# The gates' product ahead of attention's scores in each step of a fused attention and MoE kernel

## The edit

In each step TensorE makes the gates' product ahead of attention's diagonal or scores. ScalarE takes `a` and then `ab` ahead of `Rpad`'s copy (before: `a` behind it, and `ab` late in the step), while attention still runs. VectorE makes `ab` ahead of the level's scaling. The order in which each engine does the rest stays.

```diff
 # ScalarE
+                if n >= 0:
+                    copy_a(n)
+                    if u < U:
+                        take_ab(n)
                 if u < U and k >= 1:
                     pad(u, k - 1)
-                if n >= 0:
-                    copy_a(n)
                 ...
                     if k == 3:
-                        if n >= 0:
+                        if n >= 0 and u == U:
                             take_ab(n)
                         copy_last_y(u - 1)
                         copy_y(u - 1)
                 ...
                 if n >= 0:
-                    if not (1 <= u <= U and k == 3):
+                    if u >= U and not (u == U and k == 3):
                         take_ab(n)
 # VectorE
+                if n >= 0:
+                    make_ab(n)
                 if u < U:
                     if k == 0:
                         set_near(u)
                     else:
                         level(u, k - 1)
-                if n >= 0:
-                    make_ab(n)
 # TensorE
+                if 0 <= n + 1 < SLICES:
+                    go_up(n + 1)
                 if u < U:
                     if k == 0:
                         diag(u)
                 ...
                 for i in turns_in(s):
                     turn_w3(i)
-                if 0 <= n + 1 < SLICES:
-                    go_up(n + 1)
                 if 1 <= u <= U:
                     if k == 0:
                         turn_keys(u - 1)
```

## The computation

```python
def _attn_ref(r, k, v, w, u):            # (B, H, S, D) = (4, 8, 768, 48)
    for t in range(S):
        kt, vt, rt, wt = (k[:, :, t], v[:, :, t], r[:, :, t], w[:, :, t])
        cur = np.einsum('bhd,bhe->bhde', u[None] * kt, vt)
        y[:, :, t] = np.einsum('bhd,bhde->bhe', rt, state + cur)
        state = wt[:, :, :, None] * state + np.einsum('bhd,bhe->bhde', kt, vt)

def _moe_ref(x, w1, w2, w3, w_out):      # 3072 tokens, 384 -> 1024 -> 384
    h = (x @ w1) * (x @ w2) @ w3
    return h @ w_out

def _moe2_ref(x, w_gate, w1, w2):        # 8 experts, weights P from Sinkhorn
    for e in range(E):
        out += P[:, e:e + 1] * (np.maximum(x @ w1[e], 0.0) @ w2[e])
```

## Baseline

| what | value |
|---|---|
| median of three | 2032.05 us |
| the profiled execution's own time | 2033.01 us |
| its span | 2031.2 us |
| PE (TensorE) busy | 1992.4 us, 98% |
| DVE (VectorE) busy | 1359.3 us, 67% |
| ACT (ScalarE) busy | 792.2 us, 39% |
| POOL (GpSimd) busy | 599.4 us, 30% |
| granted TensorE clock | 1.0 |
| chain that ended last | PE 90%, DVE 5%, issue 2% |
| 300 to 350 us: PE, DVE, ACT busy | 49.85, 36.96, 25.93 us |

### Its profile

The page is one execution under the profiler, slowest core; times in us unless marked ns, Lnnn a source line. Parts: engine busy times, 40 slices in busy tenths (PEclk is TensorE's granted clock), DMA queues, the critical chain, the costliest instruction groups (busy, mean ns, idle before and its releaser), DMA issues.

```text
span 2031.2 us, 40259 instructions
## 1 busy us (share of the span) xinstructions
PE 1992.4 (98%) x16048; PEld 1666.3 (82%) x16048; DVE 1359.3 (67%) x2123; ACT 792.2 (39%) x1454; POOL 599.4 (30%) x873
## 2 busy tenths in 40 slices
PE   7899999999999999999999999999999999999999
PEld 4699999999877778777878888888877888888887
DVE  4677777773686777787696556665677655566656
ACT  4545555553434333333343333333334333333332
POOL 2466776770574677670030000000020000000000
PEclk9999999999999999999999999999999999999999
DMA  9543443330266677775534444344444344444442
GB/s 222 106 124 100 117 124 109 111 98 27 101 242 233 230 254 259 249 253 184 175 126 145 163 150 164 125 168 138 160 143 135 133 158 165 146 156 136 162 138 94
DMA packets 118521, 316.11 MB, mean 156 GB/s; under 512 B 11856, under 2 KB 45552, under 8 KB 118336
## 3 DMA queue, kind: packets, MB, share of 16 engines
q1 hardware_dynamic: 102432, 259.07, 39.4%
q0 software_dynamic: 14944, 53.68, 7.6%
q10 hardware_dynamic: 960, 0.79, 0.2%
HBM read 239.87 MB, written 71.27 MB: 153 GB/s over the span
## 4 chain that ended last, share of the span: by engine, by line
PE 90%; DVE 5%; issue 2%; ACT 1%; DMA 1%; SPq 0%; POOL 0%; DVEq 0%; ACTq 0%
PE ps L1604 23%; PE ps L1605 23%; PE ps L1606 22%; PE ps L1408 5%; PE ps L1409 4%; PE ps L1410 4%; PE ps L1481 2%; PE ps L1431 2%; PE ps L1520 1%; PE ps L1522 1%; DVE xs_lo L1106 1%; DVE tb L1331 1%; DVE h_lo L1299 1%; DVE tb L1294 1%; PE ps L1503 1%
## 5 line engine op out<-in xcount | busy, mean ns | idle before, releaser
L1021 ACT ACTIVATE h_hi<-tb 128x512 fp32r<-128x512 f32 x378 | 238.9, 632 | 609.3 <-DVE tb L1331 571.9
L1604 PE MATMUL ps<-h_hi,w 128*128 128x512 f32 x1152 | 452.7, 393 | 0.9 <-DVE h_lo L1299 0.8
L1605 PE MATMUL ps<-h_lo,w 128*128 128x512 f32 x1152 | 452.6, 393 | 0.0
L1606 PE MATMUL ps<-h_hi,w 128*128 128x512 f32 x1152 | 449.2, 390 | 0.0
L821 ACT ACTIVATE tb<-ps 128x512 f32<-128x512 f32 x378 | 225.1, 596 | 342.6 <-PE ps L1606 334.3
L1299 DVE SCALAR_TENSOR_TENSOR h_lo<-tb,h_hi 128x512 fp32r<-128x512 f32 x382 | 274.5, 745 | 84.0 <-ACT h_hi L1021 81.0
L1294 DVE TENSOR_TENSOR tb<-ps,tb 128x512 f32<-128x512 f32 x252 | 173.1, 687 | 177.6 <-PE ps L1606 177.1
L1290 DVE TENSOR_TENSOR tb<-tb,ps 128x512 f32<-128x512 f32 x252 | 172.2, 685 | 173.4 <-PE ps L1606 173.2
L1331 DVE SCALAR_TENSOR_TENSOR tb<-tb,Pb 128x512 f32<-128x512 f32 x348 | 258.7, 743 | 25.0 <-DVE tb L1294 0.9
L1604 PEld LDWEIGHTS ps<-h_hi,w 128*128 128x128 f32 x1152 | 216.3, 188 | 52.9 <-issue 4.1
L1606 PEld LDWEIGHTS ps<-h_hi,w 128*128 128x128 f32 x1152 | 216.3, 188 | 47.9
(11 more groups left out here) (158 smaller groups left out, 3274.7 us busy)
## 6 DMA issues: line engine op xcount, KB each, us to landing
early<-w_rows SPq DMA_DIRECT2D x63, 1024.0 KB, 5.4
late<-w_rows SPq DMA_DIRECT2D x63, 896.0 KB, 5.1
w<-w_rows SPq DMA_DIRECT2D x128, 384.0 KB, 4.3
w_rows<-batch POOLq DMA_DIRECT2D x105, 384.0 KB, 3.5
w_rows<-w SPq DMA_DIRECT2D x64, 384.0 KB, 3.1
Pb<-p_rows SPq DMA_DIRECT2D x24, 512.0 KB, 6.0
w_raw<-w POOLq DMA_DIRECT2D x16, 576.0 KB, 5.9
w_raw<-w SPq DMA_DIRECT2D x16, 576.0 KB, 6.1
```

The lines of the kernel that those rows point to most:

```text
L1021: nc.scalar.activation(h_hi[:, slot_of(G, b), :], tb[:, t_of(G, b), :], ACT.Relu).then_inc(h_hi_made, 1)
L1604: mm(o, w_hi, x_hi, start=start, stop=False, skip_group_check=True)
L1605: mm(o, w_hi, x_lo, start=False, stop=False, skip_group_check=True)
L1606: return mm(o, w_lo, x_hi, start=False, stop=stop, skip_group_check=True)
```

## Timing with the edit

About level: a run takes 0.49% more time than it did.

The changed kernel takes 2043.07 us (median of four, 2040.91 to 2045.02) against 2033.1 us of the kernel before beside it: ratio 1.0049, 95% interval 1.0036 to 1.0061, so 10 us slower. The profiled execution took 2040.91 us with a span of 2039.1 us. Its granted TensorE clock was 0.997 on average (0.996 to 0.998 in the four runs), against 1.0 in the profile before.

The account below looks back on a forecast made before the run. The prediction took TensorE as the limit while units are attended to, and summed 2032 us plus 14 us of new waits less 9 us of saved turns to 2037 us, range 2024 to 2046.

Parts of the forecast that it names:

- new waits: Ten units: TensorE waits for x's gap rows and Rpad, about 1.4 us a unit, 14 us in all.
- saved turns: Steps with a tail, three a unit: fewer changes between fp32 and fp32r products on TensorE, 9 us gained in ten units.
- an entry and a return: Switch to fp32 products at the tail (0.13 us) and back to fp32r (0.19); one of each saved, about 0.3 us.
- The wait for x's gap rows: Gates' product of a new unit (k = 7) waits for the moves of x's gap rows, 0.8 to 1.5 us a unit.
- x's split was to come 1.3 to 2.0 us later: VectorE's split of x, behind later scores and ab, estimated 1.3 to 2.0 us later, delaying the gap rows' moves.
- scores that wait for Rpad: Scores on TensorE held up until Rpad is ready, some 0.3 us a unit.
- The strongest way to the other side: x split at most 0.5 us later, moves in time, 9 us kept: 2023 us; chance of over 0.3% faster 0.22.

## Looking back

### Why the time came out as predicted, and why most of the reasons were wrong

**The main cause.** The forecast was 2037 us, 5 slower than before, in a range of 2024 to 2046; its sum was 14 us of new waits less 9 us of saved turns. The changed kernel takes 2043.07 us, 10 slower (ratio 1.0049), and two thirds of that come from one step, the first that has a gates' product. The sum had no term for it, so that the time fell into the range is luck. With that step alone in the new order, in the kernel otherwise as before, the time rose by 0.33%, 6.7 us; with it alone put back in the changed kernel, 0.13% were left, 2.6 us. In that step the product used to stand behind the scores and the last eight products of W, while VectorE finished the low part of w1 and w2. Ahead of them it finds that part unfinished: TensorE is idle for 4.6 us, and its granted clock is then 0.50 where it had been full; the 18 matmuls of the product take 3.8 us from first to last start and not 2.1. Splitting w1 and w2 one step sooner, with the order left new, took the wait away and gave 1.0010. With that step alone in the new order and W's products moved ahead too, one wait of 1.6 us was left, the clock there stayed full and the ratio was 1.0014, not 1.0033. Wait and low clock went together in that run, so none parts their prices; in the trace the wait is 4.6 us where it was 0.65, and the product at the low clock takes 1.7 us longer.

**The step that the prediction left out.** It read one steady unit at 300 us and multiplied by ten. That TensorE is the limit there, and that the change acts through turns and waits, was right. But a change of order also acts where the pipeline fills, and that step was not looked at. The trace before shows it, timeline of 85 to 90.3 us: `wab_lo`, the low part of w1 and w2, was ready at 89.97 us, and the first gates' product began at 90.02, with a wait even though scores and products of W stood ahead of it.

```profile
88.13 1.84 DVE L1106 TENSOR_TENSOR wab_lo<-wab_raw,wab_hi 128x1024 fp32r<-128x1024 f32 x1 [1.01 <-ACT wab_hi L821]
90.02 0.19 PEld L1408 LDWEIGHTS ps<-x,wab_hi 128*128 128x128 f32 x1 [0.65 <-DVE wab_lo L1106]
```

**The saved turns: 9 us, in truth about 5.** I priced an entry and a return at 0.13 + 0.19 = 0.3 us a tail, thirty times. By the starts of the matmuls, in units without a new wait, the steps of a unit lose 0.5 us in all (0.20, 0.10, 0.05 and 0.13 at k = 1 to 4, next to nothing at k = 0): under 0.2 us a tail, some 5 us in ten units. The return was saved. The entry was not: y's first eight products take 0.64 us behind scores, against 0.57 behind the gates' product before and 0.44 in the run.

**The wait for x's gap rows: 8 to 15 us, in truth 0.4 in the profiled run, between 100 and 500 us.** The first gates' product of a unit (k = 7) needs these rows, which six DMAs move once VectorE has split x; before, they had 1.6 us to spare. That product does come sooner, by the scores' 1.1 us and 0.3 of turns and gaps. But x's split was to come 1.3 to 2.0 us later, and it came at the same distance from y: 7.2 us behind, 7.3 before. Before, that split stood in VectorE's list behind ab's low part, and ab stood behind Rpad's copy on ScalarE: ab was taken at 309.18 us, its low part came at 310.50, x's split at 310.85. The change makes ab first, so the low part follows the level at once (320.71) and x's split it (321.04): what later scores cost the split, the earlier ab gave back. That term of the sum was mis-sized; the mechanism exists, with nothing to spare. The other part of the 14 us, 0.3 us a unit for scores that wait for Rpad, did not come: no such wait is listed. With w1 and w2 split sooner, one unit waited 1.8 us for these rows and the clock fell behind it; with the new order on TensorE alone, without the earlier ab, all seven units between 150 and 440 us waited, 8.0 us, and the kernel took 2057.51 us.

**The waits that came in its place.** The steady part is 2 us slower between its first and last projection, 449.3 against 447.3. The listed waits there rose from 1.3 to 6.1 us: 3.9 for the copy of x2, 1.5 for ab's low part, 0.7 for the state. The list leaves short gaps out: by the starts, the step with the first projection of a unit (k = 0) alone grew by 0.51 us a unit, as much as all the saved turns bring. Scores now stand one gates' product (2.2 us) later in the step, and what ScalarE and VectorE do in order behind them is late by as much, also where it has nothing to do with the scores. That is shown for x2 (the sum of a unit's projections), whose copy stood behind Rpad's and AT's: with the copy put ahead of them its wait is gone and the step is back to 4.76 us, from 5.17. For ab's low part and the state it is argued only. The Trainium skill says the same of these engines ("TensorE: Matmul & The Clock Gate", Architectural detail: ACT and DVE are strict FIFO), and the trace agrees, with the copy of x2 starting at 335.67 us, right behind AT's end.

**The strongest way to the other side, 2023 us, exists.** The prediction named it: x's rows come in time and only the saved turns stay. With the first step's product left behind its scores, x2 copied ahead of Rpad, and x split directly behind y with the next unit's ruk behind it, the new order takes 2024.29 us against 2031.39, ratio 0.9971 (0.9960 to 0.9981), and a unit 37.94 us against 38.39. From the first projection to the last it takes 440.6 us, against 447.3. The same split with the old order gives 0.9999: the gain is not the split's, it needs the new order with it. Neither the new order with the split but without x2's early copy was tried, nor that copy in the old order, where its wait is 0.3 us in all. The copy without the split gave 1.0004: of the 0.41 us a unit that it won at the first projection, 0.28 went back at k = 7 to the gap rows' wait (4.85 us against 4.57).

**What stays open.** Of the 9 us that the first projection is late in the profiled run, 6.4 arise in the step named; 0.5 are there from the first scores on, and some 2 come with a fall of the clock at 64 us, in a part where both kernels do the same in the same order. TensorE had been idle for 2.9 us until 0.9 us before that fall; in the kernel before it was idle there for 2.7 us and the clock stayed full. The profiles of eight of the ten other variants have such a fall at 62 to 66 us too. It is not the change's: of 78 executions of the kernel before beside the variants only 24 had a mean granted clock of 1.000, the others 0.997 to 0.999. And the last part of the kernel, the same in all, took 1483.5 us before and 1480.4 after from the start of the last projection to the last matmul, and between 1479.4 and 1484.5 us in the other variants: a single profile cannot tell 2 or 3 us.

### What to carry to other kernels

When the order within a repeated step changes, read the first step that has the moved work, and not a steady one alone: what stood ahead of it may have covered a one-time preparation. Moving a product ahead of another makes everything late that the slower engines do in order behind the second; before giving TensorE the new order, look at their lists for copies that hang on nothing of it, and move those too. Freed turns of TensorE (under 0.2 us each here) show only once the last of these waits is gone: with the first step left old the new order gave 1.0013, with x2 copied sooner 1.0004, and with x split sooner too 0.9971.

### What the runs showed of the hardware

Waits of a few microseconds can cost more than their length here. Behind 4.6 us of idle TensorE the granted clock was 0.50 for the next 5.5 us; behind 1.8 us, with w1 and w2 split one step sooner, it was 0.57 from 1 to 5 us after the wait; behind 1.6 us, with W's products moved ahead in the first step, it stayed at 1.00. The length alone does not decide: near 60 us of the span TensorE is idle once in each of the twelve profiles, in nine of them (waits of 2.4 to 3.5 us) the clock fell to 0.50 between 0.8 us before and 1.4 us after the end of that wait, and in three (2.2 to 2.7 us, the kernel before among them) it stayed full. The first product on going back from fp32 to fp32r costs 0.19 us more than one in the run, and the first eight of y behind the scores 0.20 more, so putting two fp32 blocks beside each other saves one turn and not two.
